# Routing steps moved between VectorE and GpSimd, late transfers and tables spread over expert slots, conditional weight loads

### What does this kernel compute?

```python
def _attn_ref(q, k, v, beta):                    # B, H, S, D = 4, 8, 768, 48
    k_n = k / (np.linalg.norm(k, axis=-1, keepdims=True) + 1e-06)
    for t in range(S):
        kt, vt, bt = (k_n[:, :, t], v[:, :, t], beta[:, :, t, None])
        y[:, :, t] = np.einsum('bhd,bhde->bhe', q[:, :, t], state)
        v_old = np.einsum('bhde,bhd->bhe', state, kt)
        state = state + bt[:, :, :, None] * np.einsum('bhd,bhe->bhde', kt, vt - v_old)

def _moe_ref(x, expert_emb, tau, w1, w2):        # N, D, E, F = 3072, 384, 8, 1024
    logits = xn @ en.T / tau                     # xn, en: rows over their norms
    expert_idx = np.argmax(logits, axis=1)       # the first one where two are equal
    gate_w = softmax(logits)[np.arange(N), expert_idx]
    for e in range(E):
        mask = expert_idx == e
        h = np.maximum(x[mask] @ w1[e], 0.0)
        out[mask] = gate_w[mask, None] * (h @ w2[e])

def _moe2_ref(x, w_in, w_out):                   # F = 2048
    h = np.maximum(x @ w_in, 0.0)
    return h * h @ w_out
```

### What does the change do?

1. `choose` goes to POOL, 5 steps without a reduction (comparison as a difference and `>= 0`): steps 0 to 2 behind `low_a`, 3 and 4 behind `low_part`, both in pass n for block tile n-3. The two maxima stay on DVE as `lead`: step 0 in the pass before, step 1 ahead of `store_products` 2.
2. `count` stands at the head of a pass for tile n-4; `rank` has 4 steps: two at the head of that pass straight from PSUM, two in the pass behind it (n-5). Its product with `hot` goes to POOL (`pick_rank`). The copy of the counts is gone, and PE waits with `products(n, 1)` of the next block for `s_base`.
3. `scatter` is one pass later (n-8), with the last one behind the loop.
4. `early_table` has 11 steps in the three passes n = 20 to 22, with a flag per slot, `slot_fresh`: whether the expert differs from that of slot j-2. Three of its steps go to slot 1 (`late_rows`).
5. In the slots POOL's 4 scatters wait for slots 0 and 1, its 8 writes of zero rows for slots 2 to 5, two per slot, and the staging of w_in and w_out for the end of `places_back`. The tables stand at slots 1, 2, 3, 5 and 6.
6. SP's loads of w1 and w2 for slot j > 1 have the flag as their condition: where it is 0 the transfer is left out and the semaphore counted up all the same. SP reads one register more per slot.

```diff
@@ attention, gpsimd @@
             half_a(n)
             first_tt(n)
             low_a(n)
+            choose(n - 3, 0)
+            choose(n - 3, 1)
+            choose(n - 3, 2)
+            pick_rank(n - 5)
             difference(n - 1)
             low_part(n - 1)
-            scatter(n - 7)
+            choose(n - 3, 3)
+            choose(n - 3, 4)
+            scatter(n - 8)
+        scatter(NP - B - 1)
...
@@ attention, tensor @@
-            if p == 2 and n % B == B - 1 and B <= n < NP:
-                pe.wait_ge(rt.s_copied, n // B)
+            if p == 1 and n % B == 0 and 2 * B <= n:
+                pe.wait_ge(rt.s_base, n // B)
...
             turn(n + 1, 1)
+            count(n - 4)
             new_outputs(n - 2, 1)
...
             turn(n + 1, 2)
-            count(n - 3)
...
@@ attention, vector: the new order (the old one stands in the kernel above) @@
             first_rhs(n - 1)
             first_t(n)
+            rank(n - 4, 0)
+            rank(n - 4, 1)
+            early_table(n - 5, 0)
+            early_table(n - 5, 1)
+            early_table(n - 6, 5)
+            early_table(n - 6, 6)
+            early_table(n - 7, 9)
+            early_table(n - 7, 10)
             newton_p(n, 1)
+            early_table(n - 5, 2)
             store_products(n + 1, 1)
+            early_table(n - 5, 3)
+            early_table(n - 6, 7)
             residual(n - 1)
+            early_table(n - 5, 4)
+            early_table(n - 6, 8)
             newton_p(n, 2)
+            rank(n - 5, 2)
             norm_k(n + 2)
             newton_p(n, 3)
+            lead(n - 3, 1)
+            rank(n - 5, 3)
             store_products(n + 1, 2)
+            lead(n - 2, 0)
             newton_p(n, 4)
...
@@ Routing @@
+    def lead(self, dve, logits, c, step):
+        if step == 0:
+            dve.tensor_reduce(self.tok[:, 0], logits[:, c * self.B:(c + 1) * self.B, :], AX.X, ALU.max)\
+               .then_inc(self.s_top, 1)
+        else:
+            dve.wait_ge(self.s_fall, c + 1)
+            dve.tensor_reduce(self.tok[:, 1], self.pair[:, 0], AX.X, ALU.max).then_inc(self.s_lead, 1)
+    def choose(self, pool, cs, cst, logits, c, step):
...
+        if step == 0:
+            pool.wait_ge(self.s_top, c + 1)
+            pool.tensor_tensor(self.pair[:, 0], logits[:, chosen, :], self.over_experts(self.tok[:, 0]), ALU.subtract)\
+                .then_inc(self.s_pick, 1)
+        elif step == 1:
+            pool.wait_ge(self.s_pick, 3 * c + 1)
+            pool.tensor_scalar(self.pair[:, 1], self.pair[:, 0], 0.0, None, ALU.is_ge).then_inc(self.s_pick, 1)
...
     def rank(self, dve, counted, c, step):
         if step == 0:
             dve.wait_ge(self.s_counted, c + 1)
-            wait(dve, self.s_base, c + 1)
-            dve.tensor_copy(self.counted[:, :], counted).then_inc(self.s_copied, 1)
+            dve.wait_ge(self.s_base, c + 1)
+            wait(dve, self.s_at, c)
+            dve.tensor_tensor(self.at[:, 0], counted[:, 0:B * E].rearrange("p (t e) -> p t e", e=E),
+                              self.base[:, :].unsqueeze(1).to_broadcast([P, B, E]), ALU.add).then_inc(self.s_rank, 1)
...
+    def pick_rank(self, pool, c):
+        pool.wait_ge(self.s_hot, c + 1)
+        pool.wait_ge(self.s_rank, 2 * c + 1)
+        pool.tensor_tensor(self.at[:, 1], self.at[:, 0], self.hot[:, c * self.B:(c + 1) * self.B], ALU.mult)\
+            .then_inc(self.s_at, 1)
...
@@ early_table, step 10 @@
+            dve.tensor_tensor(self.fresh_f[:, 2:NS1], self.expert_f[:, 2:NS1], self.expert_f[:, 0:NS1 - 2], ALU.not_equal)\
+               .then_inc(self.s_table, 1)
...
@@ experts, sync @@
+            fresh = rt.fresh(sp, j) if j > 1 else None
             wait(sp, s_h_ps, 2 * j - 2)
-            rt.load_w1(sp, w1, e, u)
+            rt.load_w1(sp, w1, e, u, fresh)
             wait(sp, s_y_ps, j - 1)
-            rt.load_w2(sp, w2, e, u)
+            rt.load_w2(sp, w2, e, u, fresh)
...
@@ experts, gpsimd @@
+        for part in range(rt.CHOOSE):
+            rt.choose(pool, cs, cst, logits, LAST, part)
+        rt.pick_rank(pool, LAST)
         pool.wait_ge(rt.s_place, LAST + 1)
-        for n in range(LAST * B, NT):
+        for i, n in enumerate(range(LAST * B, NT)):
+            pool.wait_ge(s_h_ps, 2 * (1 + i // 2))
             rt.scatter(pool, sorted_x, x_all, n)
         pool.wait_ge(s_ends, 1)
         for e in range(E):
+            pool.wait_ge(s_h_ps, 2 * (3 + e // 2))
             pool.indirect_dma_start(sorted_x, bass.IndirectOffsetOnAxis(ap=end_row[:, e:e + 1], axis=0),
                                     rt.zeros[:, :], None).then_inc(s_tails, 16)
+        pool.wait_ge(s_tables, 1)
...
@@ experts, vector @@
-                late_table()
+            if j == 1:
+                late_rows()
             if j == 2:
+                late_table()
+            if j == 3:
                 shift_logits()
-            if j == 4:
+            if j == 5:
                 gates()
-            if j == 5:
+            if j == 6:
                 places_back()
```

More of the change, by code:

```diff
@@ L328, in low_part, with choose, pick_rank @@
             pool.tensor_tensor(resid_hl[:, 1], resid[:, :, :], resid_hl[:, 0], ALU.subtract).then_inc(s_r, 1)
+        def choose(n, step):
+            if n % B != B - 1 or not 0 <= n < NP - B:
+                return
+            rt.choose(pool, cs, cst, logits, n // B, step)
+        def pick_rank(n):
+            if n % B != B - 1 or not 0 <= n < NP - B:
+                return
+            rt.pick_rank(pool, n // B)
         def scatter(n):
@@ L786, in _, with lead @@
         counted = front_ps[:, 1, 2 * P:2 * P + rt.CW]
-        def choose(n, step):
+        def lead(n, step):
             if n % B != B - 1 or not 0 <= n < NP - B:
@@ L793, in choose @@
                 dve.wait_ge(s_lg, n + 1)
-            rt.choose(dve, cs, cst, logits, n // B, step)
+            rt.lead(dve, logits, n // B, step)
         def rank(n, step):
@@ L992, in rank @@
[L992 to L999 removed]
+            dve.wait_ge(self.s_at, c + 1)
@@ L1005, in early_table @@
+    def pick_rank(self, pool, c):
[3 more added lines that the diff above has]
+            .then_inc(self.s_at, 1)
     def early_table(self, dve, sh, cs, cst, step):
         E, NS1 = self.E, sh.NS1
-        full, incl, step_row, before, left = [self.cnt[:, i] for i in range(5)]
+        full, incl, step_row = [self.cnt[:, i] for i in range(3)]
@@ L1112, in experts @@
     s_tails = sem("s_tails")
+    s_tables = sem("s_tables")
     s_root = sem("s_root")
@@ L1322, in places_back @@
                                           op0=ALU.mult, op1=ALU.add))
-            step(dve.scalar_tensor_tensor(out=early, in0=rt.cnt[:, 3], scalar=-float(P), in1=region,
+            step(dve.scalar_tensor_tensor(out=early, in0=before, scalar=-float(P), in1=region,
                                           op0=ALU.mult, op1=ALU.add))
@@ L1334, in places_back @@
             step(dve.tensor_tensor(tok[8], tok[7], rt.place_f[:, :], ALU.add))
-            step(dve.tensor_copy(rt.back[:, :], tok[8]))
-        for part in range(rt.CHOOSE):
-            rt.choose(dve, cs, cst, logits, LAST, part)
+            dve.tensor_copy(rt.back[:, :], tok[8]).then_inc(s_tables, 1)
+        for part in range(2):
+            rt.lead(dve, logits, LAST, part)
         for j in range(NS):
```

132 lines of the change are left out of this document (54 added, 78 removed).

### Where does the old version spend its time?

How to read it: one execution, slowest core, us unless ns; L and a number is a source line. 1 busy time by engine, 2 the same in 40 slices (tenths; PEclk the granted TensorE clock), 3 DMA queues, 4 the chain that set the end, 5 groups by cost and what they waited for, 6 DMA issues and landing times. The chain is left out here.

```text
span 1237.5 us, 24446 instructions
## 1 busy us (share of the span) xinstructions
PE 1150.9 (93%) x10176; PEld 985.7 (80%) x10176; DVE 556.2 (45%) x1242; ACT 442.8 (36%) x1038; POOL 361.0 (29%) x283
## 2 busy tenths in 40 slices
PE   2799999999999988999999999959999999999998
PEld 1488887887877876778887778849999899999997
DVE  4688788888888622221111111133343434343332
ACT  1477576766666620111101011013232333233322
POOL 3566575757656615344200000031010100000000
PEclk9999898989989968999999999979999999999999
DMA  6122122333221329999999999520000100000000
GB/s 106 20 41 41 25 53 62 78 72 72 65 68 45 118 78 342 386 358 386 363 328 324 324 337 328 195 83 26 26 27 1 51 1 27 1 26 1 26 1 26
DMA packets 140638, 152.71 MB, mean 123 GB/s; under 512 B 78504, under 2 KB 124272, under 8 KB 140528
## 3 DMA queue, kind: packets, MB, share of 16 engines
q1 hardware_dynamic: 130528, 127.75, 32.8%
q0 software_dynamic: 5536, 17.31, 4.0%
q10 hardware_dynamic: 4464, 6.10, 1.3%
HBM read 129.70 MB, written 21.43 MB: 122 GB/s over the span
## 5 line engine op out<-in xcount | busy, mean ns | idle before, releaser
L1447 PE MATMUL mlp_ps<-xg_t,win 128*128 128x512 f32 x864 | 215.5, 396 | 1.4 <-DVE xg_t L1520 1.4
L1458 PE MATMUL mlp_ps<-wout,sq_hl 128*128 128x384 f32 x1152 | 215.4, 336 | 0.0
L1458 PEld LDWEIGHTS mlp_ps<-wout,sq_hl 128*128 128x128 f32 x1152 | 204.2, 188 | 7.2
L1447 PEld LDWEIGHTS mlp_ps<-xg_t,win 128*128 128x128 f32 x864 | 160.9, 189 | 32.0 <-DVE xg_t L1520 1.8
L1191 PEld LDWEIGHTS expert_ps<-xs_t,w_sb 128*128 128x128 f32 x1488 | 173.8, 195 | 9.1 <-ACT xs_t L1217 1.0
L1191 PE MATMUL expert_ps<-xs_t,w_sb 128*128 128x128 f32 x1488 | 174.0, 278 | 0.6 <-ACT xs_t L1217 0.6
L1201 PE MATMUL expert_ps<-w_sb,ht_sb 128*128 128x384 f32 x496 | 168.0, 492 | 5.6 <-DVE ht_sb L1250 3.9
L1201 PEld LDWEIGHTS expert_ps<-w_sb,ht_sb 128*128 128x128 f32 x496 | 92.8, 192 | 64.9 <-DVE ht_sb L1250 4.9
L1527 DVE TENSOR_TENSOR sq<-relu 128x512 f32<-128x512 f32 x96 | 66.5, 692 | 160.1 <-ACT relu L1485 158.8
L748 DVE TENSOR_TENSOR p_cur<-newt,cst 128x256 f16<-128x256 f32 x288 | 108.9, 419 | 50.2 <-PE newt L394 47.4
L1422 POOL DMA_INDIRECT gathered<-sorted_y,back x24 | 25.6, 1065 | 344.2 <-POOLq L1567 201.8
(11 more groups left out here) (193 smaller groups left out, 1622.4 us busy)
## 6 DMA issues: line engine op xcount, KB each, us to landing
w_sb<-in_moe_w SPq DMA_DIRECT2D x62, 1536.0 KB, 8.1
xs<-sorted_x SPq DMA_DIRECT2D x31, 192.0 KB
sorted_y<-ys ACTq DMA_DIRECT2D x31, 192.0 KB, 6.4
k_raw<-in_k SPq DMA_DIRECT2D x24, 192.0 KB, 2.9
q_pad<-in_q SPq DMA_DIRECT2D x24, 192.0 KB, 3.9
v_raw<-in_v SPq DMA_DIRECT2D x24, 192.0 KB, 4.0
out<-o_sb SPq DMA_DIRECT2D x6, 768.0 KB, 3.5
sorted_x<-zeros SPq DMA_DIRECT2D x11, 384.0 KB, 5.3
```

Source lines behind the costliest of these rows:

```text
L1447: mm = pe.matmul(ps[:, 4 + f % 2, :], win[:, a, kd, f * P:(f + 1) * P], xg_t[:, par, b, kd], start=(kd == 0 and a + b == 0), stop=(kd == K ...
L1458: mm = pe.matmul(ps[:, t, 0:DM], sq_hl[:, f % RING, a, t * P:(t + 1) * P], wout[:, b, f], start=(f == 0 and a + b == 0), stop=(f == K2 - 1 ...
```

### What were the times without the change?

| what | value |
|---|---|
| runs, median (lowest to highest) | 1234.64 us (1233.22 to 1236.0), 3 runs |
| the profiled execution, its own time | 1239.32 us |
| its span, first to last instruction | 1237.5 us |
| mean granted PE clock | 0.963 |
| PE busy | 1150.9 us, 93% |
| DVE busy | 556.2 us, 45% |
| ACT busy | 442.8 us, 36% |
| POOL busy | 361.0 us, 29% |
| attention passes | about 54 to 457 us |
| expert slots | about 457 to 807 us |
| MLP | about 823 to 1237 us |

### What happened to the run time?

New time over old: 0.9751, so faster.

The changed kernel takes 1204.7 us (median of 4 runs, 1203.66 to 1206.8); the kernel before, in the same round, 1235.32 (4 runs, 1233.22 to 1239.04). The ratio is 0.9751, 95% interval 0.9722 to 0.978: 30.6 us faster. The forecast was 1213, in a range from 1204 to 1226, so the result lies 0.7 us inside the range's fast end, where the fifth rival stood, and the forecast had 9 us too little of the gain. The profiled execution took 1206.8 us.

A forecast was written before the change was run, and what follows sets the result against it. TensorE was taken as the bound, with gains only where it idles or runs at lower clock. Blocks 14.0, table 1.2 and slot 1 8.7 sum to 23.9 us, 1239.3 to 1215.4; median taken as 1213, range 1204 to 1226.

The forecast's parts named there:

- the fifth rival: Better than forecast: no clock fall in the blocks, 1.4 x 4 more saved, cheaper table, 3; near 1202; chance 0.10.
- Clock: Attention blocks: one 3.4 us stretch at the lower clock allowed per block, costing 1.2 us.
- Third pass: Block's third pass: five small count matmuls and two DVE instructions; bounds 0 and 0.6 us, taken as 0.35.
- Fourth: Block's fourth pass: reduction and `place` cast, held beside POOL's L328; 0.8 us, wait at L368 growing to about 1.1.
- Second: Block's second pass: `lead` step 1 costs DVE 0.25 us; POOL's three steps before L322 fit free time and slack.
- Table and fifth block: Last four full passes: eleven steps in three passes cost 4.6 of the present 5.8 us, 1.2 saved.
- Slot 1: Start of the expert slots: without the twelve-transfer burst, slot 1 falls from 19.5 to 10.85 us, 8.7 saved.
- the second reading: The 4.7 us between profiled execution and median are not part of slot 1's stall, so the median is 1210.7.
- Loads and staging: Expert slots: conditional weight loads change time by zero; staging starts some 40 us later, ending near 640, before the last slot.
- The first (not the burst): Slots: the burst isn't the cause or pairs repeat the stall; passes alone give 1219.4; chance 0.15.
- The second (the clock falls anyway): Second and fourth passes: clock still falls, block costs 5.0 instead of 2.6, table saves 0; 1224; chance 0.17.
- The third: Second pass: small POOL operations cost 0.9 us each like L322, deciding from about 0.8; 1238, slower; chance 0.05.

The follow-up runs named there:

- the version with two edits: Kernel before with the `hot` step moved one pass later, ahead of the residual, and twelve indirect transfers waiting for slots 0 to 5, two at a time: 1213.63 us.
- the one without the weights: Changed kernel with the twelve indirect transfers issued at once and the weight loads of slots 2 and 3 always skipped: 1213.71 us.

### Why was the prediction right, and where it was off?

**What bounds it, and the cause of the slow pairs: right.** One held instruction made the picking pass long and, through the clock, most of the ranking pass; moving it alone gave 16.5 us. The size was not right: 21.6 us of gain were forecast and 30.6 measured. That the time still lies in the range, by 0.7 us, is owed to the room left for the fifth rival, which had a chance of 0.10. Nearly all misses go one way.

**Clock: mis-sized.** The step "I allow one stretch of 3.4 us, 1.2 us, for the whole block" charged 4.8 us in four blocks; the profiled run shows one fall, 17.49 less 16.03 = 1.46. In the eight traces with this fourth pass (four each, PE's wait at `turn` 0.95 us) it fell in 4 of 32, so one stretch per block was far too much. That wait came ahead of each of the four falls, but is not enough for one.

**Third pass: 0 in place of 0.35**, the lower of the two bounds. **Fourth: 0.54 in place of 0.8**, for the reason given: the cast takes 0.726 us, the wait at `turn` 1.0. **Second: 0.23 to 0.34 against 0.25, but by another path.** The prediction put it on `lead` in DVE's full stretch and let POOL's three steps hide. They take 0.93 us from the first's start to L322 where 0.57 us was free, and with three more of them the pass grows one for one, while the version that moves `lead` and four other steps gains 0.1 at most. The assumed "0.4 us after its end, which is slack" was not there. With this the block costs 1.08 us on the mean, not 2.6 (1.2 if the fourth block's cast, which stands in the table's stretch, is counted here). Before, the four blocks cost 6.27 each rather than 6.1. Together: 20.7 us saved where 14.0 were forecast.

**Table and fifth block: the largest single miss, 5.2 us saved and not 1.2.** The failed step is "by the earlier trace rows they wait for it", which took every first step behind `first_t` as held for 0.73. Only what was left of POOL's `a_l` held them, 0.2 us. And the rows were not the costly ones: in the pass behind it two table steps in mid-pass were held for 1.40 and 1.07 us, and these are among the three that the change moves out to slot 1. They were not looked at one by one, and the move was counted as two steps fewer. The kernel before: the two steps (line, busy us and mean ns of one) and windows of their pass and the one behind it. Then the same two passes of the version with two edits, and the first steps behind `first_t` in the changed kernel:

```profile
L1044 DVE TENSOR_SCALAR cnt<-cnt 128x8 f32<-128x8 f32 x1 | 1.4, 1399 | 0.0
...
L1046 DVE SCALAR_TENSOR_TENSOR taken<-cnt 128x8 f32<-128x8 f32 x1 | 1.1, 1075 | 0.0
...
375.15:392.38 17.23, 15.40 (x252) 13.17 (x251) 15.74 (x43) 11.20 (x31) 11.18 (x9) 1.00 0.32 70
392.38:409.37 16.99, 16.34 (x251) 14.07 (x251) 13.24 (x38) 10.97 (x29) 10.32 (x8) 0.90 0.04 14
```

```profile
357.11:374.81 17.70, 15.87 (x252) 13.64 (x251) 15.99 (x43) 11.21 (x31) 11.19 (x9) 0.97 0.32 69
374.81:392.44 17.63, 17.23 (x250) 14.87 (x251) 12.79 (x36) 10.99 (x29) 10.36 (x8) 0.83 0.04 13
```

```profile
354.57 0.37 DVE L1051 TENSOR_TENSOR cnt_i<-base,cst 128x8 int32<-128x8 f32 x1
...
371.05 0.43 DVE L1063 TENSOR_TENSOR past<-cst,cnt 128x72 f32<-128x72 f32 x1
...
386.62 0.39 DVE L1071 SCALAR_TENSOR_TENSOR slot_f<-cst,slot_f 128x9 f32<-128x9 f32 x1
```

By passes the stretch goes from 16.49, 17.23, 16.99 and 17.08 us, the last two at clock 0.90, to 15.48, 16.48, 15.59 and 15.00, all at 1.00. So 1.7 of the 5.2 us are in the two passes that had the table's steps before and 3.5 in the two behind them, where the fifth block is picked and ranked and where the clock had fallen twice. In that block `hot` was not held (0.19 us at 405.75), and moving it doesn't help: with the two edits the pass behind the held table steps is still at 0.83. PE waits 0.93 us at L411 at the end of the pass with the held steps, in both kernels, and the lower clock begins behind that wait. No run moves those steps alone, so that they cause the fall is read from these rows and not shown.

**Slot 1: right, 8.7 forecast, 8.8 in the traces and 8.5 by taking the waits out.** Whether runs without the profiler have less of this stall was left open between 1215.4 and 1210.7; by the medians with and without the burst they have all of it, so the second reading was the right one, and the 1213 taken between the two was 2.3 us too cautious. The 4.7 us go with the clock and not with the profiler. Of 34 further executions of the kernel before, the ten with a granted clock of 0.970 or more took 1232.9 to 1237.7 us and the nine with 0.965 or less took 1238.2 to 1241.2; the profiled one had 0.963 and took 1239.32. Nor is a profiled execution always the slow one: it is the fastest of its kernel in two of the experiments.

**Loads and staging: right.** Zero each, and by their own runs. The first load for the slots, put near 422, is issued at 411.89.

**Rivals.** The first (not the burst) fell by two runs. The second (the clock falls anyway) happened in one pass of sixteen in the four blocks. The third had a real mechanism and the wrong price: 0.24 to 0.29 us per step, where 0.8 was needed; three more steps per block cost 9.5 us. The fifth came nearly true: 1204.7 where it had 1202. Against the forecast the blocks gave 6.7 us more, 3.3 of them clock, and the table's stretch 4.0. Its "1.4 x 4" for the clock doesn't match the 1.2 that the sum charges per block.

### What carries over to other kernels?

Look for the one held instruction ahead of a clock fall before redesigning what stands around it: moving that one gave over half of this change, nearly all of what the stage's blocks gained, and two small edits gave 22 of 31 us. Price a held step by what is left of the other engine's operation when it starts, and list the costliest of them one by one. Issue indirect transfers a few at a time (four did no harm here, ten did) where another engine waits for TensorE's results. Saved bytes were worth nothing here, in slots in which TensorE was full.

### What did the runs show of the hardware?

- Ten or twelve indirect transfers in one go on GpSimd (0.96 us each, 0.30 apart) keep TensorE's finished work from being seen by ScalarE, VectorE and SyncE (SP) for up to 8.3 us, until 2.1 to 2.4 us behind the last issue, with the DMA engines full or at 0.36. Four in one go hold nothing that the slot notices. Inside a burst a result finished with up to four transfers issued was seen on time; in four traces the next one, finished with five issued, was seen 2.2 to 5.0 us late (450.16 and 452.36 in one, 449.33 and 454.34 in the one without the weights), and the last ones only behind the end. ScalarE's results reach TensorE in 0.15 us all the while (452.96 and 453.11). Which part of the chip holds TensorE's reports stays open: it was not tried with another kind of GpSimd work, nor with the transfers spread over more than one tensor.
- The Trainium skill (SBUF — State Buffer, "SBUF: two separate sides") has GpSimd and a VectorE instruction with two SBUF inputs or in a two-port mode take a port pair in turn, each for a whole instruction. The runs agree for small VectorE steps beside long GpSimd ones: 0.73 against 0.17 us for a 4-element cast, 1.75 against 0.18 for `hot`. The hold is as long as the rest of the other operation: 1.2 us for the table step that starts 1.37 us ahead of the end of L297 (1.40 us in all), 0.2 us for the one that starts 0.34 us ahead of the end of `a_l` (0.37 in all).
- A small GpSimd operation (32 elements a partition) takes 0.24 to 0.31 us and, with a wait for the one before, 0.32 to 0.39 from start to start.
- The granted clock may fall after a TensorE wait of about 1 us or stay, in the same pass of the same kernel: 4 of 32. In the last pass of the two versions with the cast on GpSimd it fell (0.89) behind waits of 0.5 us at most. Where it fell in one pass only, it cost 1.1 to 1.5 us there.
- A DMA whose condition is 0 costs SP nothing that can be seen: slots of 10.85 us with and without.
